# Five token units of an attention and feed-forward kernel, cut anew: 512, 512, 512, 384, 384

## What was changed

Three units of 512 tokens and two of 384 take the place of four of 464 and one of 448. All tiles that hold a unit's columns are laid out for the widest one, 512 in place of 464 elements. The scratch that the program reserves for descriptors of dynamic DMAs is set to 2,048.

```diff
-UNITS = [464, 464, 464, 464, 448]
+UNITS = [512, 512, 512, 384, 384]
...
-    nc = bacc.Bacc("TRN2", target_bir_lowering=False, num_devices=1)
+    nc = bacc.Bacc("TRN2", target_bir_lowering=False, num_devices=1, dynamic_dma_scratch_size=2048)
```

## The computation

```python
scores = scale * np.matmul(q, k.transpose(0, 1, 3, 2))
...
scores = scores + bias.transpose(2, 0, 1)[None, :, :, :]
scores = scores - np.max(scores, axis=-1, keepdims=True)
attn = np.exp(scores)
attn = attn / (np.sum(attn, axis=-1, keepdims=True) + 1e-09)
return np.matmul(attn, v).astype(np.float32)
...
x = attn_out as 2304 tokens x 512
h = x @ w_in;  r = np.maximum(h, 0.0);  g = s * (r * r) + b;  x = g @ w_out
h = x @ w2_in; g = h - np.tanh(h);      out = g @ w2_out
```

## Baseline

| what | value |
|---|---|
| time, median of 3 runs | 1085.29 us (1084.32 to 1088.19) |
| span of the profiled execution | 1083.7 us |
| TensorE matmul busy | 1049.4 us, 97% |
| ScalarE busy | 728.5 us, 67% |
| GpSimd busy | 705.3 us, 65% |
| VectorE busy | 625.6 us, 58% |
| chain that ended last | TensorE 69%, ScalarE 14%, VectorE 6% |
| DMA busy share, 202 to 731 us, and 908 to 1084 us | 0.80 to 0.92, and 0.32 |
| granted clock | full over the whole span |

### Its profile

How to read it: one execution, slowest core, us unless ns; L and a number is a source line. 1 busy time by engine, 2 the same in 40 slices (tenths; PEclk the granted TensorE clock), 3 DMA queues, 4 the chain that set the end, 5 groups by cost and what they waited for, 6 DMA issues and landing times.

```text
span 1083.7 us, 16943 instructions
## 1 busy us (share of the span) xinstructions
PE 1049.4 (97%) x5682; PEld 910.9 (84%) x5682; DVE 625.6 (58%) x1131; ACT 728.5 (67%) x1473; POOL 705.3 (65%) x670
## 2 busy tenths in 40 slices
PE   6689999999999999999999999999999999999998
PEld 2178888888888888888888888888888888999998
DVE  7978878656875575577747755761450451440640
ACT  8979888767777687677758766873553553552652
POOL 1057877777878688868777887766455455455553
PEclk9999999999999999999999999999999999999999
DMA  5788879898889788987997799754333333333331
GB/s 190 255 277 262 276 199 211 215 261 221 199 218 268 200 203 242 231 224 192 257 251 178 191 269 247 183 152 120 112 114 97 102 116 123 120 117 104 99 119 63
DMA packets 190673, 202.59 MB, mean 187 GB/s; under 512 B 131181, under 2 KB 135066, under 8 KB 190586
## 3 DMA queue, kind: packets, MB, share of 16 engines
q1 hardware_dynamic: 190442, 201.42, 68.3%
q10 hardware_dynamic: 144, 0.07, 0.0%
HBM read 155.22 MB, written 15.71 MB: 158 GB/s over the span
## 4 chain that ended last, share of the span: by engine, by line
PE 69%; ACT 14%; issue 7%; DVE 6%; POOL 2%; DMA 1%; DVEq 0%; SPq 0%; POOLq 0%; ACTq 0%
PE ps_f L991 19%; PE ps_f L993 19%; PE ps_f L992 19%; ACT x_raw L377 2%; DVE g_buf L1051 2%; PE ps_o L592 2%; ACT planes L688 2%; PE ps_s L636 2%; ACT gh L1004 2%; PE ps_o L595 2%; DVE g_buf L1054 2%; PE ps_s L637 1%; ACT ps_t L700 1%; ACT ps_s L700 1%; ACT stage L394 1%
## 5 line engine op out<-in xcount | busy, mean ns | idle before, releaser
L948 POOL TENSOR_TENSOR wl<-w_raw,wh 128x512 fp32r<-128x512 f32 x318 | 417.4, 1317 | 249.7 <-ACT wh L941 248.4
L991 PE MATMUL ps_f<-gh,wh 128*128 128x464 f32 (+1 forms) x640 | 242.8, 379 | 2.9 <-DVE g_buf L1051 2.3
L991 PE MATMUL ps_f<-xh,wh 128*128 128x464 f32 (+1 forms) x640 | 240.8, 376 | 2.1 <-DVE g_buf L1051 1.5
L993 PE MATMUL ps_f<-xh,wl 128*128 128x464 f32 (+1 forms) x640 | 237.4, 371 | 0.0
L992 PE MATMUL ps_f<-gl,wh 128*128 128x464 f32 (+1 forms) x640 | 237.3, 371 | 0.0
L992 PE MATMUL ps_f<-xl,wh 128*128 128x464 f32 (+1 forms) x640 | 237.1, 371 | 0.0
L993 PE MATMUL ps_f<-gh,wl 128*128 128x464 f32 (+1 forms) x640 | 237.1, 371 | 0.0
L941 ACT ACTIVATE wh<-w_raw 128x512 fp32r<-128x512 f32 x318 | 196.5, 623 | 48.9 <-PE ps_f L993 48.4
L991 PEld LDWEIGHTS ps_f<-gh,wh 128*128 128x128 f32 x640 | 120.8, 189 | 16.6 <-DVE g_buf L1051 3.4
L991 PEld LDWEIGHTS ps_f<-xh,wh 128*128 128x128 f32 x640 | 120.5, 188 | 15.7 <-DVE g_buf L1051 2.3
L993 PEld LDWEIGHTS ps_f<-xh,wl 128*128 128x128 f32 x640 | 120.1, 188 | 13.5
(11 more groups left out here) (129 smaller groups left out, 1703.9 us busy)
## 6 DMA issues: line engine op xcount, KB each, us to landing
w_raw<-in_w_out SPq DMA_DIRECT2D x80, 512.0 KB, 3.6
w_raw<-in_w_in SPq DMA_DIRECT2D x79, 512.0 KB, 3.6
bias_t<-bias_flat SPq DMA_DIRECT2D x128, 288.0 KB, 4.0
bias_flat<-stage SPq DMA_DIRECT2D x36, 295.5 KB, 2.3
k_raw<-in_kt SPq DMA_DIRECT2D x32, 288.0 KB, 4.0
q_raw<-in_qt SPq DMA_DIRECT2D x32, 288.0 KB, 3.6
v_raw<-in_vt SPq DMA_DIRECT2D x23, 288.0 KB, 3.3
bias_t<-bias_flat SPq DMA_DIRECT2D x31, 144.0 KB, 4.0
```

What stands on the lines that cost most here:

```text
L948: pool.tensor_tensor(wl[:, b % RING, :, :], raw_block(b), wh[:, b % RING, :, :].bitcast(F32), ALU.subtract).then_inc(w_lo_done, 1)
L991: pe.matmul(acc, hi, rhs_h[:, k0 + kk, 0:T], start=(first and kk == 0), stop=False)
L993: mm = pe.matmul(acc, lo, rhs_h[:, k0 + kk, 0:T], start=False, stop=(last and kk == 3))
```

## Measured

The kernel now needs 1.8% less time.

| | before | after |
|---|---|---|
| time, median | 1085.78 us (1084.32 to 1088.19) | 1066.77 us (1066.42 to 1067.27) |
| ratio, 95% interval | | 0.982 (0.9806 to 0.9835) |
| span of the profiled execution | 1083.7 us | 1064.6 us |
| TensorE / ScalarE / GpSimd / VectorE busy | 1049.4 / 728.5 / 705.3 / 625.6 us | 1036.3 / 732.2 / 705.7 / 616.2 us |
| chain that ended last | TensorE 69%, ScalarE 14% | TensorE 90%, ScalarE 5% |

A forecast was written before the change was run, and what follows sets the result against it. TensorE was taken to bound the kernel from end to end; feed-forward matmuls go from 796.9 to 788.7 us, saving 8 us, taken as 7, so 1,078 us is predicted, with a range of 1,070 to 1,091 us.

The forecast's parts named there:

- the sum of columns and the number of matmuls stay: Feed-forward units: the change only moves columns between units; 2,304 tokens and 5 units of 768 matmuls stay.
- 464 columns pay a surplus: Feed-forward matmuls of the old units: 209.4 ns each against 206.7 on the line, 2.7 ns more than their columns.
- the paces of before: Old feed-forward matmuls, from starts counted in 40 us: 209.4 ns at 464 columns, 200.0 at 448; 796.9 us in all.
- took off 1 us more for caution: Total gain: 8 us by pace, taken as 7 because part of the surplus may stay at 512 columns.
- a line through 288 columns (132.5 ns) and 448: Matmul pace by width, 0.422 ns a column: 512 columns take 227.0 ns and 384 take 173.0; 788.7 us after.
- multiples of 32 columns: Matmul widths: the two even widths on the line, 288 and 448, pay no surplus, while 464 does.
- no wait is there to be filled: TensorE, also in the three units with attention steps: it bounds the kernel throughout, so only matmul pace can move the end.
- the short units might starve: Units of 384: a 12-matmul block lasts 2.08 us, ScalarE needs about 1.7 us, so it still hides with less room.
- 512 columns might pay still more than 464: Rival at 512 columns: surplus grows 0.59 ns a column above 448, giving 237.7 ns and an end at about 1,102 us.

## Review

### Why the kernel got faster, and by more than was forecast

Measured: 1085.8 us before, 1066.8 us after, ratio 0.982. The forecast was 1,078 us with a range of 1,070 to 1,091.

**Main cause: most of the gain is the pace of a feed-forward matmul, 13.6 of 19.1 us.** The forecast said that the sum of columns and the number of matmuls stay, that 464 columns pay a surplus, and that 512 and 384 don't. That held. It put 512 columns at 227.0 ns and 384 at 173.0; an undisturbed unit has 226.7 and 173.3. Mis-sized was the surplus of the old widths: the forecast took the paces of before from counts in a stretch of 40 us (209.4 and 200.0 ns), and a count includes the matmuls cut by the edges. From start to start they are 210.6 and 202.2 ns. That term is 802.1 us and not 796.9, so the gain by pace is 13.6 us and not 8; the forecast then took off 1 us more for caution.

That the two new paces came out right was luck. They lay on a line through 288 columns (132.5 ns) and 448, taken as free of surplus. The 448 columns do pay one, and the count hid it, because it was too low by about as much (200.0 in place of 202.2). With 202.2 the same line gives 230.1 and 174.3 ns, and a gain by pace of 4 us.

**The reason given for the cheap widths, multiples of 32 columns, was wrong.** 448 and 480 are multiples of 32; 448 columns pay 37 to 38 cycles beyond their columns and 480 pay 40, where 512, 384, 320 and 256 pay 32. Width is only one of three conditions. The other two are in addresses, which the forecast never looked at. With the new units and rows of 528 elements in place of 512 the kernel took 1078.2 us; with the weight tiles moved up by 64 bytes, and not one other difference, 1082.6 us; by 128 bytes, 1079.2 us. With the old widths and rows of 512 it took 1084.9 us, so the layout alone gives 2 us, and units of 480 and 432 in the good layout took 1078.7. The change reaches the small pace because it has, at the same time, widths that can have it, rows that are a multiple of 256 bytes long, and weights that start at the same place within 256 bytes as the rows. The third was so before as well; the first two came with 512. The Trainium skill, page "TensorE: Matmul & The Clock Gate", Part 2, says that TensorE has two independent read ports and that loading the next weights takes no read bandwidth from the running matmul. One would not expect from it that the weights' address matters, and here moving them by 64 bytes cost 16 us. Whether it is read bandwidth that is lost, and what inside the chip makes the difference, wasn't shown.

**The step that failed: "no wait is there to be filled".** Of the 12 us that the forecast missed, 5.6 are the mis-sized pace of before, 1 is its caution, and 6.1 are here; the two ends of the kernel took 0.6 back. The forecast read one group of matmuls with 2.9 us of idle time, and took TensorE for bound by itself in the loaded units. It was idle for 6.7 of their 616 us, and its weight loads waited for other engines for 14.8 us; after the change these are 0.8 and 2.8 us. With the feed-forward matmuls' pace taken out, 6.1 us of the gain come from the loaded units; the forecast had put this at nothing. The border between the two parts is not sharp: with the weights moved by 64 bytes the undisturbed pace of 512 columns rose by 6.6 ns, which would be 15.2 us over the three loaded units, and they grew by 10.3. The same widths with the short units first took 1103.2 us, 36 more than in the order of the change, and in its two short loaded units the weight loads waited 34.5 us for other engines. So the other engines do set a least time there. The wider a loaded unit, the more of their work hides behind its matmuls; their waits go 14.8, 7.9 and 2.8 us at 464, 480 and 512 columns. Not all of the 12 us came through: the eleven distances between the starts of a block that follows a step are longer than undisturbed ones, in sum by 8.5 us over 119 such blocks before and by 12.4 us after.

**Whose work it was.** There are two chains. One is the planes of the attention step: score, row sum, ScalarE's high plane, VectorE's low plane, next score. Cutting ScalarE's link by 0.37 us a step took 5.1 us off the old kernel, and cutting VectorE's by 0.47 took 4.1. The other starts at GpSimd: its passes that make the low parts of q and k hold up VectorE's `gl` pass, which takes 1.46 us beside one of them and 0.70 without. Cutting these passes to a ninth took 6.2 us off the old kernel and at most 1 us off the new one. How much of that came by the contention, and how much by GpSimd's queue being shorter, wasn't separated. The Trainium skill, page "SBUF — State Buffer", "Who interferes with whom", says that a VectorE instruction with two SBUF inputs contends with a GpSimd instruction that reads SBUF. The traces agree, 1.46 against 0.70 us in one place, and 1.13 against 0.67 us on average over the kernel. Cutting VectorE's pass over the scores to a quarter, which was expected to bring 4 to 8 us, brought 1.6; that pass hardly held either chain.

**What else the forecast weighed.** That the short units might starve: they don't at 384, where no wait shows in the last two units. They do at 256 (5.1 us of waits, 1073.1 us in all). That 512 columns might pay still more than 464: they pay less. That freeing scratch does nothing by itself: 1086.8 against 1087.1 us.

What stays open: why 320 and 256 columns have the small pace and 432, 448, 464 and 480 don't, in the same layout; and whether the weights and the rows have to share one place within 256 bytes, or to be at this one.

### What to carry to other kernels

When a kernel is bound by a long run of equal matmuls, read the pace from start to start, not from a count in a stretch, and compare it at two widths: a surplus of 6 to 9 cycles a matmul is 10 to 15 us over 3,840 of them, and row length, the weights' address and the width each can bring it. When background work rides along with some blocks and not with others, give the wide blocks to those that carry it, and check the waits of the weight loads, not only the idle time of the matmuls. A tile that is moved by 64 bytes can cost nearly all that a change brings, here 16 of 19 us.

### What the runs showed of the hardware that was not expected

- Weights moved by 64 bytes against the moving rows, nothing else changed: 384 columns from 173.3 to 176.7 ns, 512 from 226.7 to 233.3, the kernel from 1067 to 1083 us.
- Rows of 1,792 and 2,048 bytes have the small pace at 384 columns (173.3 ns), rows of 2,112 bytes don't (176.1 ns).
- With good rows and weights, 512, 384, 320 and 256 columns take columns plus 32 cycles; 464, 448 and 432 take 37 to 38, and 480 take 40.
- A VectorE pass with two SBUF inputs takes 0.67 us on average (464 columns) when GpSimd runs nothing beside it, and 1.13 us when GpSimd covers over 60% of it.
- A wait on TensorE can be hidden from its busy time: cutting ScalarE's plane pass shortened the loaded units by 5.3 us, while TensorE's idle time there fell by only 1.1 us (from 6.7 to 5.6).
